# Mixture-of-experts kernel: the first expert in two blocks of 128 slots with the weights as moving operand, and the first two products of the dense layer issued ahead of the second flag

**Profiler page.** How to read it: one execution, slowest core, us unless ns; L and a number is a source line. 1 busy time by engine, 2 the same in 40 slices (tenths; PEclk the granted TensorE clock), 3 DMA queues, 4 the chain that set the end, 5 groups by cost and what they waited for, 6 DMA issues and landing times.

```text
span 480.9 us, 8937 instructions
## 1 busy us (share of the span) xinstructions
PE 428.2 (89%) x3440; PEld 399.6 (83%) x3440; DVE 334.7 (70%) x656; ACT 242.6 (50%) x484; POOL 136.0 (28%) x112
## 2 busy tenths in 40 slices
PE   2577799999999999999999999905999999999994
PEld 1354588999889999899999999804999999999993
DVE  1586779887886766876666888652877867967831
ACT  3182567766654546554466666520643644553420
POOL 0520212324314423124333375140022033023112
PEclk9797999999999999999999999965999999999998
DMA  8999663830023030200070010019286676667200
GB/s 287 409 359 393 232 191 113 279 94 2 11 84 110 35 94 1 65 30 33 23 261 0 3 49 1 0 55 329 92 278 210 220 250 213 248 202 258 81 31 31
DMA packets 31477, 68.00 MB, mean 141 GB/s; under 512 B 2612, under 2 KB 22092, under 8 KB 31040
## 3 DMA queue, kind: packets, MB, share of 16 engines
q1 hardware_dynamic: 24640, 53.09, 32.7%
q10 hardware_dynamic: 4480, 9.49, 5.2%
q0 software_dynamic: 2304, 4.74, 2.7%
HBM read 55.47 MB, written 14.19 MB: 145 GB/s over the span
## 4 chain that ended last, share of the span: by engine, by line
PE 76%; DMA 10%; DVE 5%; issue 4%; ACT 1%; POOL 1%; POOLq 0%; SPq 0%; ACTq 0%; DVEq 0%
PE acc L1272 21%; PE bank L1255 20%; DMA xs<-dispatched 8%; PE bank L1317 7%; PE acc L1317 7%; PE bankA L1232 3%; PE bank L1304 3%; PE bankA L1304 3%; PE bankA L1170 2%; PE bankA L1152 2%; PE bankA L1255 2%; PE acc L1284 1%; PE bankA L1154 1%; DMA nl<-in_f_logit 1%; PE bank L1206 1%
## 5 line engine op out<-in xcount | busy, mean ns | idle before, releaser
L481 POOL TENSOR_SCALAR mu<-mu 128x384 f32<-128x384 f32 x64 | 79.9, 1248 | 179.8 <-ACT mu L603 179.7
L871 DVE TENSOR_TENSOR g_raw<-mh,ml 128x384 f32<-128x384 f32 x64 | 35.9, 562 | 48.7 <-ACT ml L611 48.3
L1272 PE MATMUL acc<-w_out_hi,g_hi 128*128 128x392 f32 x192 | 65.7, 342 | 0.7 <-DVE g_lo L884 0.5
L961 DVE TENSOR_TENSOR w_lo<-stage,w_hi 128x768 fp32r<-128x768 f32 x64 | 59.7, 953 | 9.1 <-ACT w_hi L620 9.1
L1272 PE MATMUL acc<-w_out_hi,g_lo 128*128 128x392 f32 x192 | 65.2, 340 | 0.0
L1272 PE MATMUL acc<-w_out_lo,g_hi 128*128 128x392 f32 x192 | 65.2, 340 | 0.0
L1255 PE MATMUL bank<-xT_hi,w_in_hi 128*128 128x384 f32 x177 | 64.5, 365 | 0.6 <-issue 0.4
L500 POOL DMA_INDIRECT out<-xa,tok x24 | 28.5, 1189 | 126.0 <-DVE xa L992 108.1
L1255 PE MATMUL bank<-xT_lo,w_in_hi 128*128 128x384 f32 x177 | 59.5, 336 | 0.0
L1255 PE MATMUL bank<-xT_hi,w_in_lo 128*128 128x384 f32 x177 | 59.4, 336 | 0.0
L613 ACT ACTIVATE g_hi<-g_raw 128x384 fp32r<-128x384 f32 x64 | 33.6, 525 | 44.0 <-DVE g_raw L871 44.0
(11 more groups left out here) (164 smaller groups left out, 1034.9 us busy)
## 6 DMA issues: line engine op xcount, KB each, us to landing
stage<-in_moe_w SPq DMA_DIRECT2D x16, 1536.0 KB, 7.6
qkk<-in_qk SPq DMA_DIRECT2D x12, 704.0 KB, 4.6
dispatched<-far SPq DMA_DIRECT2D x4, 1158.0 KB, 10.7
xs<-dispatched SPq DMA_DIRECT2D x8, 579.0 KB, 7.3
vt<-in_v SPq DMA_DIRECT2D x12, 384.0 KB, 4.3
w_in_raw<-in_moe_w_in ACTq DMA_DIRECT2D x4, 768.0 KB, 9.6
w_turned<-in_moe_w_out_turned ACTq DMA_DIRECT2D x1, 3072.0 KB, 18.0
w_out_raw<-in_moe_w_out ACTq DMA_DIRECT2D x2, 1536.0 KB, 16.6
```

The source lines that it names most:

```text
L481: nc.gpsimd.tensor_scalar(mu[:, n % 2], mu[:, n % 2], E20, None, ALU.min).then_inc(s_um, 1)
L871: vec.tensor_tensor(g_raw[:, (n - 1) % GR], mh[:, (n - 1) % 2], ml[:, (n - 1) % 2], ALU.mult).then_inc(s_g, 1)
L961: vec.tensor_tensor(lo[:, part], stage[m][:, part], hi[:, part].bitcast(FP32), ALU.subtract).then_inc(s_lo, 1)
L1272: last = mm(acc_bank[j][:, 0:WO], gT[a][:, n % GR, j * P:(j + 1) * P], w[b][:, f], start=(f == 0 and a == b), stop=(f == NF1 - 1 and a == 1))
```

**Starting point.**

| | before |
|---|---|
| median of three runs | 482.64 us (481.05 to 482.66) |
| profiled execution, its own time | 482.74 us |
| its span in the profile | 480.9 us |
| TensorE busy | 428.2 us (89%) |
| VectorE, ScalarE, GpSimd busy | 334.7, 242.6, 136.0 us |
| TensorE busy in 100 to 300 us | 198.84 of 200 us |
| TensorE busy in 300 to 340 us | 21.77 of 40 us |
| granted TensorE clock in 318 to 322, 322 to 326, 326 to 330, 330 to 334 us | 0.50 in each |
| TensorE busy in 340 to 358 us and in 380 to 413 us | 18.00 of 18 and 33.00 of 33 us |
| TensorE busy in 40 to 60 us | 15.82 of 20 us |

**Task.**

```python
# 1. gated linear attention, token by token, for 2 x 8 heads of 768 tokens x 48
state = f[:, :, t, :, None] * state + einsum('bhd,bhe->bhde', k[:, :, t], v[:, :, t])
y[:, :, t] = einsum('bhd,bhde->bhe', q[:, :, t], state)
# 2. dense layer over 1536 tokens x 384, hidden 2048
h = x @ w_in
g = h * tanh(softplus(h))
x = g @ w_out
# 3. eight experts, one per token, hidden 1024, at most 384 tokens each
expert_idx = argmax(x @ w_gate);  gate_w = softmax(x @ w_gate)[expert_idx]
disp[e, counts[e]] = x[i]; counts[e] += 1        # tokens in order
h = maximum(einsum('ecd,edf->ecf', disp, w1), 0)
y = einsum('ecf,efd->ecd', h, w2)
out[i] = gate_w[i] * y[expert_idx[i], pos[i]]
```

**Modification.**

- Expert 0 is worked in two blocks of 128 slots. The first block holds the slots that the first three groups have filled; it is read back during the last group, and transposed there. Should expert 0 hold fewer than 128 tokens by then, its later tokens are shifted to the second block (`shift`).
- Of the second block, the slots filled so far are transposed on TensorE, and the tokens of the last group are added by products with one-hot matrices (`next_rows`), straight from the tiles in SBUF.
- For both blocks `up` has the slots as stationary and the weights as moving operand (512 columns), and the hidden values are transposed afterwards (`h_turn`). One third of the first half is issued before the last two `down` of the dense layer.
- Slots of the other experts are read in two pieces (two blocks, then the third), and expert 1's ahead of expert 0's second reading.
- In the opening, `up` 0 and 1 of the dense layer are issued on TensorE before the second flag is read (`ahead`), and the sums for that flag are made in two steps.

The diff, cut to its core:

```diff
-FIRST = 2
+FIRST, LATE = 2, GATES[-1][0]
+HELD, FIRST_ROWS = 10, 13
...
-    return out + [("total", 1), ("flag", 1), ("pre", TG), ("mix", TG), ("state", TG, 0)]
+        else:
+            out += [("total", 2), ("ahead", 0)]
+        if T == 1:
+            out.append(("total", 1))
+    return out + [("flag", 1), ("pre", TG), ("mix", TG), ("ahead", 1), ("state", TG, 0)]
...
+        if g == NG - 1 and i == HELD:
+            out.append(("held",))
+        if g == NG - 1 and i == FIRST_ROWS:
+            out.append(("first_rows",))
+        if n == NG * NF1:
+            out.append(("first_up", 0, 0))
...
-    out = [("choice", g), ("hi", 0, 4), ("hi", 0, 5), ("lo", 0, 4), ("place", g, NT)]
-    out += [("scatter", T + j) for j in range(TG)]
-    out += [("count",), ("lo", 0, 5), ("split", 0, 6), ("split", 0, 7)]
+    out = [("choice", g), ("first_up", 0, 1), ("first_up", 0, 2), ("first_relu", 0), ("hi", 0, 4), ("lo", 0, 4)]
+    out += [("first_up", 1, 0), ("first_up", 1, 1), ("count",), ("place", g, NT), ("first_up", 1, 2), ("first_relu", 1)]
+    out += [("first_turn", 0), ("first_turn", 1), ("next_rows",)]
+    out += [("scatter", T + j) for j in range(TG)] + [("first_hidden", 0), ("first_hidden", 1), ("most",)]
+    out += [("split", 0, i) for i in range(5, 8)]
...
+            sp.wait_ge(s_h, (NG - 1) * NF1)
             for i in range(2 * TG):
+                sp.wait_ge(s_sc[i], 16 * (2 if i < TG else 1))
+            load_slots(0, 0, SB).then_inc(s_early, 16)
+            load_expert(1, 0)
+            for i in range(TG, 2 * TG):
                 sp.wait_ge(s_sc[i], 16 * (NG // 2))
-            for e in range(E):
-                if e:
-                    load_expert(e)
-                if e >= 2:
-                    sp.wait_ge(s_yo, (e - 1) * SC)
-                    sp.wait_ge(s_te, (e - 1) * SB)
-                    sp.wait_ge(s_te3, e - 1)
-                    sp.wait_ge(s_tk, e - 1)
-                sp.dma_start(xs[:, e % 2], disp[e * CAP:(e + 1) * CAP, :].rearrange("(c p) n -> p c n", p=P)
-                             ).then_inc(s_xs[e % 2], 16)
+            sp.wait_ge(s_te2, 1)
+            load_slots(1, 0, SB).then_inc(s_xs[1], 16)
+            load_expert(1, 1)
+            load_slots(0, 0, SB).then_inc(s_xs[0], 16)
+            for e in range(2):
+                load_slots(e, SB, SC).then_inc(s_xs3[e], 16)
+            for e in range(2, E):
+                load_expert(e, 0)
+                load_expert(e, 1)
+                sp.wait_ge(s_yo, (e - 1) * SC)
+                sp.wait_ge(s_te, (e - 1) * SB)
+                sp.wait_ge(s_te3, e - 1)
+                sp.wait_ge(s_tk, e - 1)
+                load_slots(e, 0, SB).then_inc(s_xs[e % 2], 16)
+                load_slots(e, SB, SC).then_inc(s_xs3[e % 2], 16)
...
+            def h_relu(c, i):
+                act.wait_ge(s_eh1, 2 * c + i + 1)
+                if c:
+                    act.wait_ge(s_ht1, i + 1)
+                nc.scalar.activation(h1[:, i * HALF:(i + 1) * HALF], h_bank[i], ACT.Relu).then_inc(s_er1, 1)
+            def h_hi(c, i):
+                act.wait_ge(s_ht1, 2 * c + i + 1)
+                if c == 0:
+                    act.wait_ge(s_dn, NG * NF1)
+                nc.scalar.activation(hs[0][h_part(c, i)], turned_h(i), ACT.Copy).then_inc(s_hh1, 1)
+            def first_expert():
+                for i in range(2):
+                    h_relu(1, i)
+                for i in range(2):
+                    split(1, i)
+                for i in range(2):
+                    h_hi(1, i)
+                for i in range(2, 8):
+                    split(1, i)
+                act.sem_inc(s_er, 2 * NF2)
...
+                if g == NG - 1:
+                    dve.wait_ge(s_cnt, 1)
+                    vec.scalar_tensor_tensor(sh[:, E + 1:E + 2], counted[:, 0:1], sh[:, E:E + 1], sh[:, 0:1], ALU.is_le,
+                                             ALU.mult).then_inc(s_sx, 1)
+                    dve.wait_ge(s_sx, 1)
+                    vec.scalar_tensor_tensor(e0, oh[:, g % 2, :, 0], sh[:, E + 1:E + 2], e0, ALU.mult, ALU.add
+                                             ).then_inc(s_sx, 1)
+                    dve.wait_ge(s_sx, 2)
                 vec.tensor_tensor(slot[:, g % 2, :, 0], e0, sl, ALU.add).then_inc(s_row, 1)
+                if g == NG - 1:
+                    vec.tensor_tensor(rc[:, 6], e0, sl, ALU.add).then_inc(s_sx, 1)
+                    dve.wait_ge(s_sx, 3)
+                    for j in range(TG):
+                        vec.tensor_scalar(hot[:, j], c_("lane"), rc[:, 6, j:j + 1], None, ALU.is_equal
+                                          ).then_inc(s_hot, 1)
...
+            def shift():
+                dve.wait_ge(s_held, 1)
+                dve.wait_ge(s_zsh, 1)
+                vec.tensor_scalar(sh[:, E:E + 1], held[:, 0:1], float(P), float(P), ALU.min, ALU.add).then_inc(s_lim, 1)
+                dve.wait_ge(s_lim, 1)
+                vec.tensor_scalar(sh[:, 0:1], sh[:, E:E + 1], -1.0, float(2 * P), ALU.mult, ALU.add).then_inc(s_lim, 1)
+            def first_rows():
+                hi, lo = xe1
+                rows = A1[:, 0:DM].rearrange("p (c t) -> p c t", c=KC)
+                dve.wait_ge(s_te1, 1)
+                vec.tensor_copy(hi[:], rows).then_inc(s_xh1, 1)
+                dve.wait_ge(s_xh1, 1)
+                vec.tensor_tensor(lo[:], rows, hi[:].bitcast(FP32), ALU.subtract).then_inc(s_xe1, 1)
+            def h_lo(c, i):
+                dve.wait_ge(s_hh1, 2 * c + i + 1)
+                part = h_part(c, i)
+                vec.tensor_tensor(hs[1][part], turned_h(i), hs[0][part].bitcast(FP32), ALU.subtract).then_inc(s_hl1, 1)
...
+            def first_expert():
+                hi, lo = (x[:, 0, :, P:2 * P] for x in xe)
+                rows = b0[:, 0:DM].rearrange("p (c t) -> p c t", c=KC)
+                dve.wait_ge(s_te2, 1)
+                vec.tensor_copy(hi, rows).then_inc(s_xh, SB)
+                dve.wait_ge(s_xh, SB)
+                vec.tensor_tensor(lo, rows, hi.bitcast(FP32), ALU.subtract).then_inc(s_xe, SB)
+                for i in range(2):
+                    split(1, i)
+                for i in range(2):
+                    h_lo(1, i)
+                dve.sem_inc(s_hl, NF2)
+                for i in range(2, 4):
+                    split(1, i)
+                rows_in(1)
+                tokens(0)
+                for c in range(SB):
+                    scale(0, c, min(P, NARROW - c * P))
+                for i in range(4, 8):
+                    split(1, i)
+                skip_last_slots(0)
...
+                elif i == 1:
+                    sums_read(2, unsafe)
+                    for T in range(TG, LATE):
+                        r, q = divmod(T - TG, QUARTERS)
+                        mm(acc[q * PIECE:(q + 1) * PIECE, r, 0:DM], ones, nl[:, T, 0:DM], start=True, stop=True)
...
+            def h_up(x, i, kcs):
+                w = [x_[:].rearrange("p (c f) -> p c f", c=KC) for x_ in wts[0][0]]
+                for kc in kcs:
+                    for a, b in parts:
+                        last = mm(h_bank[i], x[b][kc], w[a][:, kc, i * HALF:(i + 1) * HALF],
+                                  start=(kc == 0 and a == b), stop=(kc == KC - 1 and a == 1))
+                return last
+            def h_turn(c, i):
+                pe.wait_ge(s_er1, 2 * c + i + 1)
+                for f in range(QUAD):
+                    part = slice(f * P, (f + 1) * P)
+                    last = nc.tensor.transpose(turned_bank[i][:, part], h1[:, i * HALF + f * P:i * HALF + (f + 1) * P], ident)
+                last.then_inc(s_ht1, 1)
+            def first_up(i, kc):
+                if i == 0 and kc == 0:
+                    pe.wait_ge(s_lo, 4)
+                    pe.wait_ge(s_xe1, 1)
+                    pe.wait_ge(s_hn, NG * NF1)
+                last = h_up([[x[:, c] for c in range(KC)] for x in xe1], i, [kc])
+                if kc == KC - 1:
+                    last.then_inc(s_eh1, 1)
+            def next_rows():
+                g = NG - 1
+                for j in range(TG):
+                    pe.wait_ge(s_xa[j], NG)
+                pe.wait_ge(s_lg, NG)
+                for kc in range(KC):
+                    rows = slice(kc * P, (kc + 1) * P)
+                    mm(b0[:, rows], xs[:, 0, 1, rows], ident, start=True, stop=False)
+                    for j in range(TG):
+                        pe.wait_ge(s_hot, j + 1)
+                        last = mm(b0[:, rows], xa[:, g % 2 * TG + j, rows], hot[:, j], start=False, stop=(j == TG - 1))
+                last.then_inc(s_te2, 1)
+            def down_first(c, bank, rows):
+                w = [x[:].rearrange("p (c n) -> p c n", c=NF2) for x in wts[0][1]]
+                for f in range(NF2):
+                    if f % QUAD == 0:
+                        pe.wait_ge(s_hl1, 2 * c + f // QUAD + 1)
+                    if c == 0 and f % 2 == 0:
+                        pe.wait_ge(s_lo, 4 + f // 2 + 1)
```

(181 more changed lines are left out.)

**Outcome.** The edit saved 1.1% of the run time.

| | before | after |
|---|---|---|
| median of 12 runs | 482.65 us (481.05 to 484.45) | 477.68 us (475.29 to 480.99) |
| ratio after/before | | 0.9894, 95% interval 0.9876 to 0.9912 |
| profiled execution, its own time | 482.74 us | 479.25 us |
| its span in the profile | 480.9 us | 477.3 us |

The change makes the kernel 5.0 us faster; 12.6 us were forecast, and the time lies outside the range of 465.5 to 475.5 us. The profiled execution took 1.6 us more than the median, so the traces show 3.6 us of the gain. Ratios are of fast runs alone, and a run over 1.5% above the fastest of its kernel counts as slow, which leaves one run of the first experiment (475.1 us) out of its ratio.

What follows compares the result with a forecast made beforehand. TensorE was taken to bound the kernel, with a 17.8 us hole before expert 0. A gain of 11 to 12 us there plus 1 to 1.5 us in the opening gave 470 us, from 482.65 us; range 465.5 to 475.5.

Steps and rivals of the forecast that it cites:

- expert 0 can be taken off the scatter: Before expert 0: its 17 us of work fills TensorE's 17.8 us hole while expert 1's rows make the round trip.
- work without a gap: Among the experts: TensorE is busy on matmuls throughout, with a hole only before expert 0.
- The gain in expert 0, 11 to 12 us: Up to 20.1 us of hole and low clock, less about 4.1 us added work and 4 to 5 us left idle.
- the 4 to 5 us: Idle left around expert 0: one-hot wait, flag reading, second block's relu, turning and splitting, expert 1's start behind VectorE's splits.
- the added transposes and one-hot products: On TensorE for expert 0: 16 transposes and 12 one-hot products at 0.147 us each, about 4.1 us.
- 2.3 us of low clock: Behind the old hole, transposes and expert 0's first `up` run slow; some 2.3 us in all, by estimate.
- The flag: Its reading before the experts, one of four waits sharing an estimated 4 to 5 us, with no size of its own.
- three other waits: Around expert 0: the one-hot; relu, turning and splitting in the second block; expert 1's start behind VectorE's splits.
- The opening: `up` 0 (1.82 us) fills the wait for VectorE's maximum (1.24 us), part of the sums goes earlier: 1 to 1.5 us.
- The way to the other side: First block's longer chain, expert 1's slots and weights behind it, idle as long as the scatter: 486 us; slower, chance 0.04.

Runs made afterwards that it cites:

- the first experiment: The changed kernel with the slots of expert 2 read ahead of its second weight matrix: 471.4 us, ratio 0.9743 to the kernel before.

**Why the prediction was wrong.**

- **That expert 0 can be taken off the scatter was right.** TensorE's idle time between the dense layer and expert 1 fell from 17.8 to 5.9 us, with no wait for the scatter left.
- **The main cause of the shortfall is a wait that the change makes one expert later.** The prediction ended its sum at the start of expert 1 and let the experts behind it run on as before. But expert 1, counted from the last scaling of expert 0 to its own, takes 23.1 us in the changed kernel, 18.1 us before: TensorE waits 3.7 us for the slots of expert 2, and at the low clock behind that the transposes and the first `down` take 1.3 us longer. In the kernel before, these slots landed just as TensorE came to them (it waited 0.8 us), so there was no slack, though the prediction had TensorE work without a gap there. These slots may be read as soon as expert 0 is scaled, but in SyncE's queue their read stands behind the load of expert 2's second weight matrix, which waits until VectorE has made the last split of expert 1. The new order of VectorE puts four of these splits (3.55 us) behind expert 0's last scaling. With the read of these slots put ahead of that load, and nothing else changed, the kernel took 471.4 us in place of 477.7, expert 1 took 17.8 us, and the time lies within the forecast range. So the order of one queue cost most of the shortfall of 7.6 us. Some of these 6.3 us are the clock: in that kernel's profile the first `down` of expert 0 ran 2.6 us shorter, at the full clock, though the edit does not touch it.
- **The gain in expert 0, 11 to 12 us, was oversized.** In the profiled executions 6.7 us came. The idle time left over, 5.9 us, is near the 4 to 5 us that were put down for it, and the added transposes and one-hot products took 5.2 us for 4.1. What the sum left out is the clock. It counted 2.3 us of low clock as won back (the trace before has about 3.3: the first `up` of expert 0 took 10.7 us for the 8.1 of a later expert, its transposes 0.7 us longer) and put down none as left. It took the two `down` of expert 0 at 4.17 us each, and they took 7.06 and 6.00 us, 4.7 us more: the granted clock was 0.50 from 324 to 329 us (the level of 1.2 GHz) and 0.57 on average from 339 to 343 us (that level for most of it), each time behind idle time that the change left (3.11 and 2.35 us).
- **The flag was undersized.** It was lumped with three other waits in the 4 to 5 us. Before, its reading and the jump to the experts' code lay hidden under the 13.6 us of waiting for the scatter; with that gone they stand open at 3.11 us. With the flag, branch and jump left out on TensorE, ScalarE and VectorE the idle time was gone, the first `down` took 4.19 us and the kernel 473.75 us, 3.9 us less. How these 3.9 us divide between idle time and clock is open: the profiled stretch up to the end of expert 0 shortened by 6.1 us, 3.1 of idle time and 2.9 of clock, but in the other profiles the clock cost 0.3 and 1.8 us behind much the same idle time. The Trainium skill (Runtime: NRT & Kernel Launch, Instruction fetch mechanics) says that a taken branch to code outside the fetched pages makes the engine wait for that code to come in; the 3.11 us that went with the jump agree, but no run here parts the jump from the reading of the flag.
- **The opening was near its forecast.** 1 to 1.5 us were forecast; with the opening put back the kernel took 479.63 us, so by the medians it gives about 2.0 us. The two `up` do fill the wait for the flag, and `up` 1 ends 5 us before the time at which `up` 0 used to end. But the later wait for ScalarE's gate weights grows from 1.21 to 2.65 us, the clock is low behind it (0.61 from 58 to 64 us, 1.00 before), and at the end of the dense layer the trace shows 0.9 us.
- **The way to the other side, idle time as long as before, at the low clock and on top of 4 us of added work (486 us), did not come about.** The low clock came in part. Late slots came too, but they were those of expert 2, not of expert 1 as that way had it.

**What to carry to other kernels.**

When a stage is taken off the critical path, follow every in-order queue one stage further: the transfer needed next may stand behind one whose own condition the new order has made later. A flag or a jump that was free under a long wait has its full price once the wait is gone. And work moved into a hole runs at the clock that the rest of the hole leaves, so the waits that remain can count twice: here two waits of 5.5 us in all were followed by 4.7 us of low clock in one profile.

**What the runs showed of the hardware that was not expected.**

The clock behind much the same idle time was not the same from kernel to kernel. Behind 3.11, 3.07 and 2.95 us of idle time in the same place, 24 equal products took 7.06, 6.00 and 4.43 us; without idle time 4.19 and 4.17 us. The windows of the kernel with the slots of expert 2 first:

```profile
324.00:329.00 5.00, 5.00 (x28) 4.57 (x27) 0.77 (x2) 0.10 (x1) 0.00 (x0) 1.00 0.74 237
...
334.00:339.00 5.00, 4.21 (x16) 4.06 (x17) 4.93 (x9) 4.38 (x6) 0.00 (x0) 0.66 0.07 14
```

Here the clock held behind the first idle time and fell behind the second, shorter one of 2.35 us. Behind those 2.35 us, the same in all five profiles with the changed experts, the second `down` took 5.83 to 6.01 us in four and 4.41 us in the kernel without the flag and with the slots first. The Trainium skill (TensorE: Matmul & The Clock Gate, What's actually happening) calls the number of matmuls at the low clock at the start of a kernel variable from run to run; the products here are in mid-kernel, and their spread is of that kind. The single times of the changed kernel are spread wider (475.29 to 480.99 us) than before (481.05 to 484.45), as such a clock would make them. That it is the cause is not shown: the mean granted clocks of the twelve executions hardly follow their times (the longest had 0.979, the shortest 0.975).
